# Layer 1 of a fused attention and two-MLP kernel: moved halves of query tiles, fewer mask operations, a changed load order

### What does this kernel compute?

```python
def _attn_ref(q, k, v, n_sink, window):          # q, k, v: (2, 8, 768, 64), n_sink 4, window 128
    scores = scale * np.matmul(q, k.transpose(0, 1, 3, 2))
    is_sink = pos[None, :] < int(n_sink)
    rel = pos[:, None] - pos[None, :]
    keep = is_sink | ((rel >= 0) & (rel < int(window)))
    scores = np.where(keep, scores, -1000000000.0)
    a = np.exp(scores - np.max(scores, axis=-1, keepdims=True))
    return np.matmul(a / (np.sum(a, axis=-1, keepdims=True) + 1e-09), v)

x = attention, tokens by channels                # (1536, 512)
h = np.maximum(x @ w_in, 0.0)                    # first MLP, d_ff 2048
x = h * h @ w_out
h = x @ w_in2                                    # second MLP, d_ff 2048
P = a[0] + a[1] * h + a[2] * h**2 + a[3] * h**3
Q = 1.0 + np.abs(b[0]) * np.abs(h) + np.abs(b[1]) * h**2
out = (P / (Q + 1e-06)) @ w_out2
```

### Which lines change?

- The events of each block are listed anew. The first A event leaves block 0 and stands at the end of the lead. The last tile's low part has no event slot of its own any more. For the other tiles X runs one half behind A and on ScalarE in `later`, L three halves behind A. For the last tile of a block X and L run in `step`, at the first half of the next MLP step.
- VectorE's sums of a tile move from `later` to `step`.
- The low parts of weight tiles 8 to 15 go from VectorE to GpSimd, behind its other work of the lead.
- The masks are built in fewer operations, in part ahead of the arrival of the limits, and masks 1 to 3 stand behind units 1 to 3 of the lead.
- The unused matmuls at the start are six.
- Loads of the first groups' keys, queries and values stand ahead of weights; in the turn of group k the weight tile is k - 2 and no longer k, and later turns carry tiles 3k-22 to 3k-20 in place of 3k-20 to 3k-18.

```diff
--- before.py
+++ after.py
...
@@ -219,37 +219,34 @@
         def done_at(s):
             return [qt for qt in range(QT) if slots_before(qt) == s]
-        def steps():
-            found = []
-            for p in range(LEAD // 2, P_ALL + 2):
-                qt = p // PAIRS - 1
+        def steps(blk):
+            first = PAIRS * QT * (blk + 1) + 1 if blk else LEAD // 2
+            found = [("B", first)]
+            for p in range(first + 1, PAIRS * QT * (blk + 2) + 2):
                 found.append(("A", p))
-                if p % PAIRS == 1:
-                    found += [("M", qt), ("X", qt)]
-                    if qt % QT == QT - 1:
-                        found.append(("L", qt))
-                if p <= P_ALL:
+                if p < PAIRS * QT * (blk + 2) + 1:
                     found.append(("B", p))
-                if p % PAIRS == 1 and qt % QT < QT - 1:
-                    found.append(("L", qt))
                 if p % PAIRS == 0:
-                    found.append(("F", qt))
+                    found.append(("F", p // PAIRS - 1))
             return found
         def halves_of(blk):
-            found = steps()
-            ends = [found.index(("L", QT * (b + 2) - 1)) + 1 for b in range(BLOCKS - 1)]
-            halves, e, gap = [[] for _ in range(2 * FT)], -1, 14 if blk else 6
-            for kind, n in found[ends[blk - 1] if blk else 0:ends[blk]]:
-                if kind in "ABF" or (kind == "L" and n % QT == QT - 1):
-                    e += 1
-                half = e + e // gap
-                if kind == "X":
-                    half = e + 1 + (e + 1) // gap
+            halves = [[] for _ in range(2 * FT)]
+            for e, (kind, n) in enumerate(steps(blk)):
+                half = e + (e // 14 if blk else min(e, 1) + e // 6)
                 halves[half].append((kind, n))
+                if kind == "A" and n % PAIRS == 1:
+                    qt = n // PAIRS - 1
+                    at_once = half + 2 - half % 2
+                    halves[half].append(("M", qt))
+                    halves[at_once if qt % QT == QT - 1 else half + 1].append(("X", qt))
+                    halves[at_once if qt % QT == QT - 1 else half + 3].append(("L", qt))
             return halves
         def events(blk, i, half):
...
@@ -410,22 +407,20 @@
             load_q(1)
             def banded():
-                load_weights(0, 0)
                 load_v(1)
                 load_k(2)
                 load_q(2)
+                load_weights(0, 0)
                 load_k(3)
-                load_weights(0, 1)
+                load_q(3)
                 load_v(2)
                 load_v(3)
+                load_weights(0, 1)
                 load_sinks(0)
-                load_q(3)
-                load_weights(0, 2)
-                load_weights(0, 3)
                 for k in range(4, EARLY + 2):
                     load_k(k)
                     load_q(k)
-                    load_weights(0, k)
+                    load_weights(0, k - 2)
                     if k <= EARLY:
                         load_v(k)
...
@@ -433,7 +428,7 @@
                     if k < GROUPS:
                         load_k(k)
                         load_q(k)
-                    for i in range(3 * k - 20, min(3 * k - 17, FT)):
+                    for i in range(3 * k - 22, min(3 * k - 19, FT)):
                         load_weights(0, i)
                     if k in (14, 20):
                         store_y((14, 20).index(k))
...
@@ -517,9 +512,9 @@
                 pool.tensor_scalar(weights[:, i, HI, :, :], weights_raw[i][:, LO, :], 1.0, 0.0,
                                    ALU.mult, ALU.add).then_inc(w_high, 1)
-            def weight_low(i):
-                pool.wait_ge(w_high, i + 1)
+            def weight_low(i, high, count):
+                pool.wait_ge(high, count)
                 for n in range(4):
                     c, cols = n // 2, slice(n % 2 * DM // 2, (n % 2 + 1) * DM // 2)
                     raw = weights_raw[i][:, LO, c * DM + n % 2 * DM // 2:c * DM + (n % 2 + 1) * DM // 2]
...
@@ -569,16 +564,19 @@
             def banded():
                 for i in range(6):
                     weight_high(0, i)
-                    weight_low(i)
+                    weight_low(i, w_high, i + 1)
                 pool.wait_ge(ks_loaded, 16)
                 split_earlier(EARLY)
                 weight_high(0, 6)
-                weight_low(6)
+                weight_low(6, w_high, 7)
                 split_kq(EARLY)
                 split_earlier(EARLY + 1)
                 weight_high(0, 7)
-                weight_low(7)
+                weight_low(7, w_high, 8)
                 split_kq(EARLY + 1)
+                for i in range(EARLY_W, FT):
+                    weight_low(i, w_high_late, i - EARLY_W + 1)
             def full():
                 for loaded in (*k_loaded[0:2], *q_loaded[0:2], bv_loaded[0]):
                     pool.wait_ge(loaded, 16)
...
@@ -774,10 +772,12 @@
                             spread(n // PAIRS - 1)
                     if kind == "F":
                         inv_copy(n)
-                    if kind == "X":
+                    if kind == "X" and n % QT == QT - 1:
                         x_high(n)
                 def later(kind, n):
+                    if kind == "X" and n % QT < QT - 1:
+                        x_high(n)
                     if kind == "B" and n % 2 and EARLY + 2 <= n // 2 + 2 < GROUPS:
                         split_high(n // 2 + 2)
...
@@ -791,6 +791,7 @@
                     slot(s)
                     for qt in done_at(s):
                         tile_out(qt)
+                step("A", LEAD // 2)
                 square(0, 0)
                 hidden(0, 0)
...
@@ -926,10 +927,13 @@
             rel, sink = sq[:, 0, 0:2 * P], sq[:, 0, 2 * P:3 * P]
-            seen, either = sq[:, 1, 0:2 * P], sq[:, 1, 2 * P:3 * P]
+            late, spare = sq[:, 1, 0:2 * P], sq[:, 1, 2 * P:3 * P]
             rel_iota = bprobs[:, 0, :, :].rearrange("p g n -> p (g n)")
             dve.wait_ge(iota_ready, 2)
             link(nc.vector.tensor_copy(sq[:, 0, 0:3 * P], rel_iota[:, 0:3 * P].bitcast(I32)))
+            link(nc.vector.tensor_scalar(late, rel, 0.0, MASKED, ALU.is_lt, ALU.mult))
+            link(nc.vector.tensor_tensor(rel, rel, late, ALU.add))
             dve.wait_ge(consts_loaded, 16)
             link(nc.vector.tensor_copy(limits[:, :], limit_words[:, :, 0].bitcast(U32)))
...
@@ -998,43 +1002,34 @@
                     dve.wait_ge(mm1_done, blk * FT + i + 1 + CREDIT)
                     nc.vector.tensor_scalar(sq[:, i % 2, :], h_ps[:, 0:NT], 0.0, None, ALU.max).then_inc(h_read, 1)
-                def weight_low_late(i):
-                    dve.wait_ge(w_high_late, i - EARLY_W + 1)
-                    dve.wait_ge(w_ready, EARLY_W)
-                    nc.vector.tensor_tensor(weights[:, i, LO, :, :].rearrange("p c n -> p (c n)"),
-                                            weights_raw[i][:, LO, :],
-                                            weights[:, i, HI, :, :].rearrange("p c n -> p (c n)").bitcast(F32),
-                                            ALU.subtract).then_inc(w_ready, 1)
-                def bias(kind, first, last, of):
-                    return nc.vector.tensor_scalar(band_bias[:, kind, first:last], of, MASKED / SCALE,
-                                                   -MASKED / SCALE, ALU.mult, ALU.add)
+                def bias(out, of, limit):
+                    return nc.vector.tensor_scalar(out, of, limits[:, limit:limit + 1], -MASKED / SCALE,
+                                                   ALU.is_ge, ALU.mult)
                 front, back, end = SINK_CAP, SINK_CAP + P, BAND
-                before, own = seen[:, 0:P], seen[:, P:2 * P]
+                before, own = rel[:, 0:P], rel[:, P:2 * P]
+                def either(kind, of):
+                    link(bias(spare, of, 1))
+                    link(nc.vector.tensor_tensor(band_bias[:, kind, front:back], spare, sink, ALU.max))
                 def masks(i):
                     if i == 0:
-                        nc.vector.tensor_scalar(sink, sink, limits[:, 0:1], None, ALU.is_lt)
-                        link(nc.vector.tensor_scalar(seen, rel, limits[:, 1:2], None, ALU.is_lt))
-                        link(nc.vector.scalar_tensor_tensor(out=seen, in0=rel, scalar=0.0, in1=seen,
-                                                            op0=ALU.is_ge, op1=ALU.mult))
-                        link(nc.vector.tensor_tensor(either, own, sink, ALU.max))
-                        link(bias(0, front, back, either))
+                        link(bias(sink, sink, 0))
+                        either(0, own)
                     elif i == 1:
-                        link(nc.vector.tensor_tensor(either, before, sink, ALU.max))
-                        bias(1, front, back, either)
-                        link(bias(1, back, end, own))
+                        either(1, before)
```

(34 more changed lines are left out.)

### What did one profiled run look like?

The page is one execution under the profiler, slowest core; times in us unless marked ns, Lnnn a source line. Parts: engine busy times, 40 slices in busy tenths (PEclk is TensorE's granted clock), DMA queues, the critical chain, the costliest instruction groups (busy, mean ns, idle before and its releaser), DMA issues.

```text
span 664.8 us, 10440 instructions
## 1 busy us (share of the span) xinstructions
PE 643.2 (97%) x3798; PEld 597.9 (90%) x3798; DVE 455.2 (68%) x702; ACT 392.5 (59%) x867; POOL 257.5 (39%) x282
## 2 busy tenths in 40 slices
PE   8999998999999999999999999999999999999997
PEld 6889888999999999989999998889899999999995
DVE  5655565454555455443466678999899989998995
ACT  4655755454655465533322267678877787778874
POOL 3985000000000000000022247777777777777773
PEclk9999999999999999999999999999999999999999
DMA  8866311043111051000134430002100210001001
GB/s 247 272 180 223 110 40 40 1 136 102 40 41 41 5 171 40 10 9 1 36 128 124 127 93 2 1 0 96 49 0 1 95 49 1 1 0 49 0 1 52
DMA packets 28970, 43.48 MB, mean 65 GB/s; under 512 B 4080, under 2 KB 19440, under 8 KB 28400
## 3 DMA queue, kind: packets, MB, share of 16 engines
q1 hardware_dynamic: 28912, 42.74, 19.7%
HBM read 36.44 MB, written 6.29 MB: 64 GB/s over the span
## 4 chain that ended last, share of the span: by engine, by line
PE 79%; DVE 13%; ACT 3%; issue 3%; POOL 2%; DMA 0%; DVEq 0%; ACTq 0%; SPq 0%
PE h_ps L1314 23%; PE y_ps L1326 18%; PE y_ps L1603 15%; PE s_ps L1314 7%; PE o_ps L1314 3%; DVE s_ps L989 3%; PE o_ps L1424 3%; PE s_ps L1368 2%; PE s_ps L1381 2%; DVE o_ps L989 2%; DVE p_buf L992 1%; DVE p_buf L983 1%; DVE h_ps L989 1%; PE s_ps L1364 1%; PE o_ps L1433 1%
## 5 line engine op out<-in xcount | busy, mean ns | idle before, releaser
L1314 PE MATMUL h_ps<-xT,weights 128*128 128x384 f32 x960 | 189.3, 339 | 3.3 <-DVE xT L1103 2.8
L1314 PEld LDWEIGHTS h_ps<-xT,weights 128*128 128x128 f32 x960 | 167.1, 188 | 8.1 <-issue 6.8
L1326 PE MATMUL y_ps<-hid,weights 128*128 128x384 f32 x768 | 154.9, 342 | 0.0
L517 POOL TENSOR_SCALAR weights<-weights_raw 128x1024 fp32r<-128x1024 f32 x24 | 25.3, 1053 | 320.4 <-DMA weights_raw<-in_w_pack 320.2
L1603 PE MATMUL y_ps<-weights,hid 128*128 128x512 f32 x576 | 144.5, 396 | 2.5 <-POOL hid L607 1.2
L1326 PEld LDWEIGHTS y_ps<-hid,weights 128*128 128x128 f32 x768 | 133.7, 188 | 1.0 <-issue 1.0
L1603 PEld LDWEIGHTS y_ps<-weights,hid 128*128 128x128 f32 x576 | 107.1, 188 | 24.8 <-POOL hid L607 2.8
L690 ACT ACTIVATE sq<-sq 128x384 f32<-128x384 f32 x64 | 33.5, 524 | 122.4 <-DVE sq L999 122.4
L989 DVE RECIPROCAL s_ps<-q_buf 128x384 f32<-128x384 f32 x31 | 79.4, 2562 | 3.5 <-DVE p_buf L983 0.5
L607 POOL TENSOR_TENSOR hid<-p_buf,hid 128x384 fp32r<-128x384 f32 x63 | 64.7, 1026 | 40.4 <-ACT hid L872 40.0
L598 POOL TENSOR_TENSOR q_buf<-h_abs,q_buf 128x384 f32<-128x384 f32 x64 | 65.1, 1017 | 34.4 <-ACT q_buf L663 31.9
(11 more groups left out here) (121 smaller groups left out, 826.6 us busy)
## 6 DMA issues: line engine op xcount, KB each, us to landing
weights_raw<-in_w_pack SPq DMA_DIRECT2D x32, 512.0 KB, 3.8
bk_raw<-in_k_pack SPq DMA_DIRECT2D x24, 256.0 KB, 3.4
q_pair<-in_q_pack SPq DMA_DIRECT2D x21, 256.0 KB, 3.3
bv<-in_v_pack SPq DMA_DIRECT2D x24, 128.0 KB, 2.3
y_scratch<-xT SPq DMA_DIRECT2D x2, 1536.0 KB, 6.2
xT<-y_scratch SPq DMA_DIRECT2D x2, 1536.0 KB, 6.5
out_y<-out_stage SPq DMA_DIRECT2D x3, 768.0 KB, 3.5
inv_cols<-in_q_pack SPq DMA_DIRECT2D x3, 256.0 KB, 4.2
```

The lines of the kernel that those rows point to most:

```text
L1314: ins = nc.tensor.matmul(bank, weights[:, i, wp, W_IN, t * P:(t + 1) * P], x, start=(t == 0 and n == 0), stop=(t == KC - 1 and n == 2))
L1326: ins = nc.tensor.matmul(y_ps[:, m, 0:NT], weights[:, i, wp, W_OUT, m * P:(m + 1) * P], hid[:, i % 2, gp, :], start=(i == 0 and n == 0), s ...
```

### How fast was the old version?

| | |
|---|---|
| time, median of 3 | 666.26 us (666.07 to 667.27) |
| profiled execution: its time, its span | 666.64 us, 664.8 us |
| granted TensorE clock, mean | 0.999 |
| busy: TensorE (PE) / VectorE (DVE) / ScalarE (ACT) / GpSimd (POOL) | 643.2 / 455.2 / 392.5 / 257.5 us |
| PE not busy: 0 to 60 us | 4.3 us |
| PE not busy: 60 to 300 us | 9.6 us |
| PE not busy: 300 to 400 / 400 to 500 / 500 to 600 / 600 to 665 us | 1.9 / 1.5 / 0.0 / 4.5 us |
| POOL busy, five stretches of 10 us from 10 us on | 8.5, 9.8, 9.5, 8.6, 9.5 us |
| POOL after 60.2 us | idle until the fourth block |
| weight loads issued in the turns of groups 5, 6, 7, 8 (they carry tiles 5, 6, 7, 8) | 23.84, 28.14, 33.69, 39.73 us |
| a weight tile's load, median from issue to landing | 3.8 us |
| POOL starts splitting weight tile 5 | 30.81 us |
| the nine unused matmuls, start and length | 2.04 us, 5.77 us |

### What did the forecast say?

The prediction took TensorE, busy 97% of the span, as the bound, its waiting being what can be won. Terms: 3.5 + 2.8 + 1.7 + 2.0 - 2.5 = 7.5 us saved, giving 658.8 us, between 655.5 and 663.5.

### What happened to the run time?

The kernel now needs 1.5% less time.

| | before | changed |
|---|---|---|
| median | 666.62 us (666.07 to 667.27, 4 runs) | 656.62 us (656.16 to 657.34, 4 runs) |
| ratio | | 0.9851, 95% interval 0.9834 to 0.9868 |
| span of the profiled execution | 664.8 us | 654.6 us |
| last transposition of the lead starts | 39.82 us | 38.59 us |
| first score of group 8 starts | 51.05 us | 53.30 us |

The change saves 10.0 us. The last three rows are from the profiled executions (the last is the span less the start above it): at its end the lead is 1.23 us ahead, at the first score of group 8 the kernel is 2.25 us behind, and 12.5 us are won after that.

What follows compares the result with a forecast made beforehand.

Steps and rivals of the forecast that it cites:

- What bounds the kernel: Whole kernel: TensorE, busy 97% of the span; what the first three blocks and the lead lose is kept to the end.
- The five waits before scores: TensorE, 60 to 340 us: ScalarE held by X delays the next scores; 3.5 of 4.4 us won with X in `later`.
- the three block ends: TensorE's waits at the block ends: 2.8 us fall away, because L now stands ahead of the next ReLU.
- The low parts of eight weight tiles to GpSimd: TensorE's waits for VectorE's maxima: 1.7 of 2.3 us won, since VectorE's weight work goes to GpSimd.
- The lead: Start of kernel: fewer masks bring the first row maximum about 1 us earlier; loads and first A event give about 1 us more.
- The late weights: GpSimd: weight tile 5 comes later, the split of group 8 ends at about 52 us, needed at about 49; 2.5 us lost.
- The strongest way to slower: Block 0: later weights hold GpSimd, then loads and ScalarE's high parts, a stall repeating with each group; 669 us; slower: 0.07.

### Why was the prediction right in its range, and where its terms were wrong?

**The main cause.** The kernel got faster by 10.0 us (666.62 to 656.62) because two operations were moved in their engines' program order. ScalarE no longer makes the high part of a finished query tile (X), which has to wait for VectorE's division, ahead of the copy that frees the next score bank; this holds for the first two tiles of each block. VectorE makes the low part of a block's last tile (L) ahead of the ReLU and not behind it. These two moves alone, put on the kernel before, took it from 667.27 to 658.23 us, 9.0 us, on one chip. Each was also shown from the other side: with X put back in the changed kernel the five waits of 0.9 us before TensorE's scores returned (4.4 us in all, 662.32 us), with L put back in it the three waits at the block ends returned (2.8 us, 660.90 us). The Trainium skill says in "PSUM — Partial Sum Buffer", section "Engine vs sequencer instructions", that the queues of ScalarE, VectorE and GpSimd are strict FIFO. By that rule an operation that isn't ready holds all behind it, and the traces agree: before, ScalarE idled 1.29 us for the division while the copy stood behind it; after, it idles 0.53 us at the same operation, with the copy already done.

**What bounds the kernel: right.** The forecast said that TensorE's waiting in the first three blocks is kept to the end. From 100 to 300 us TensorE's idle time went from 7.51 us to none, and the gain came through to the end.

**The five waits before scores (3.5 us expected) and the three block ends (2.8 us): cause right, sizes too small.** All eight went, and 9.0 us were measured where 6.3 us had been counted. Two things were mis-sized. Only 3.5 of the 4.4 us in the five waits were counted, and all went. And the idle time was taken as the price: from start to start a stall shown as 0.90 us cost 1.06 us, and one shown as 0.93 us cost 1.09 us. Eight such stalls come to 8.6 us, where their idle times sum to 7.2 us.

**The low parts of eight weight tiles to GpSimd (1.7 us): cause right, too small.** Giving them back to VectorE, with the old order of loads in both kernels, cost 3.2 us (656.60 to 659.79), and three waits of TensorE for the row maxima returned (2.4 us of idle time).

**The lead (2.0 us): one of its terms was wrong.** Fewer masks were to bring the first row maximum 1 us earlier, and the new loads with the first A event ahead of the MLP 1 us more. The first row maximum came 1.32 us earlier and the lead ended 1.23 us earlier. The masks alone did not do that. The first score had started at 7.64 us, behind nine unused matmuls, too late for a maximum at 7.00 us; with six it started at 6.29 us. And with the old order of loads the early maximum was worth nothing: it came at 7.18 us, but then a score waited 1.3 us, and the lead ended at 40.07 us, against 39.82 us before the change. The step that failed is that the first A event ahead of the MLP was counted as a gain. It waits there 1.91 us for ScalarE's copy of the unit before, a time that the first twelve hidden matmuls had filled, with a wait of only 0.50 us. With that event put back inside the MLP, and the loads in the old order, the kernel took 652.85 us against 656.60 us with the old order of loads alone. As an estimate from the rows, some 1.4 us of these 3.75 are the shorter wait and some 1.6 us a fall of the granted clock that went away with it; the rest was not taken apart.

**The late weights (2.5 us of loss): the mechanism was there, its price came about otherwise.** The split of group 8 ended at 53.15 us. The forecast said 52, though its own delay of 6.5 us, on 47.2 us before, gives 53.7. The chain of work that ended last goes from the load of weight tile 5, issued at 32.19 us, through GpSimd's work to this split and then to the score at 53.30 us. So the split set the whole loss of 2.25 us against 51.05 us before, and in the changed kernel the early A event added nothing that shows. TensorE's wait for the split was only 1.1 us because the early A event had made TensorE late itself: it was ready at about 52.2 us where the forecast had 49. A second wait of 1.2 us that the forecast did not list came from the same cause, as the late group 8 held the next weight loads, and these held ScalarE. Yet the old order of loads gave 656.60 us, about the same as the new one (656.62). Without GpSimd's wait it still scored group 8 only at 55.24 us, as it had lost 1.3 us in the lead and about 1.6 us to the clock; behind that score it won 1.7 us more than the changed kernel. How these parts would settle without the clock's fall is open.

**The sum.** Up to the first score of group 8 the forecast had 2.0 less 2.5, a loss of 0.5 us, and the trace has a loss of 2.25 us. Behind it the forecast had 8.0 us and the trace has 12.5 us, near the 9.0 us of the two moves and the 3.2 us of the weight work. The errors had opposite signs, so the forecast of 658.8 us lay 2.2 us off the measured 656.62 us, within its range. That it came so near is in part luck.

**The strongest way to slower** was a stall that repeats with each group of block 0. It did not come: there was one wait on GpSimd and one through ScalarE, 2.3 us in all, and none after 63 us in that block.

### What carries over to other kernels?

In an engine that works in order, put what others wait for ahead of what itself has to wait; look for the operation that idles just ahead of the one whose reader is the bottleneck, since a wait marked issue on TensorE hid ScalarE behind it here. Price a stall from start to start against an undisturbed copy of the same pair (1.06 us here), not by the idle column (0.90 us). Work brought forward helps only if its inputs come forward too: ask what ran in that place before and which wait it covered.

### What did the runs show of the hardware?

TensorE's granted clock can fall behind a short wait. After an idle time of 1.91 us in the early A event it went to 0.87, 0.50 and 0.78 in the three following stretches of 2 us, from 42 to 48 us, in the kernel with the old order of loads; 36 matmuls that took 3.69 us from start to start in the changed kernel (41.91 to 45.60 us) took 5.27 us there (43.39 to 48.66 us), 1.6 us more. In the changed kernel's profiled execution the same wait of 1.91 us left the clock at 1.00, so the wait alone does not decide it. In the two kernels that had X or L put back the 1.91 us left it at 1.00 too, but it averaged 0.83 from 50 to 60 us, after a wait of 1.78 us on GpSimd. The Trainium skill says in "TensorE: Matmul & The Clock Gate", section "What's actually happening", that the throttled state is the default and activity releases it; the rows agree that the fall followed idle time. Waits of 0.9 us spread over the blocks never lowered it: from 60 to 600 us it stood at 1.00 in every stretch of 2 us in the kernel before.
